# Attention, Fourier mixing and two MLPs on one core: a copy between two exponentials, two projection units side by side, transform products in another place, and an earlier parting of halves

### What does this kernel compute?

```python
def phi(x):
    proj = np.einsum('bhsd,df->bhsf', x, w_phi)
    proj = proj - np.max(np.abs(proj), axis=-1, keepdims=True)
    return np.concatenate([np.exp(proj), np.exp(-proj)], axis=-1)
q_p, k_p = phi(q), phi(k)
kv = np.einsum('bhsf,bhsd->bhfd', k_p, v)
z = np.sum(k_p, axis=2)
x = num(q_p, kv) / (den(q_p, z) + 1e-6)             # heads side by side: (B, S, 512)
u = x + np.real(np.fft.fft(np.fft.fft(x, axis=1), axis=2))
x = u + np.maximum(norm(u) @ w_ch1, 0.0) @ w_ch2     # first MLP
out = x + np.maximum((norm(x) * g_ln) @ w_ch1b, 0.0) @ w_ch2b   # second MLP
```

### What was edited?

Pair 0's second kv copy is placed between the two exponentials of pair 1's q. In slots 2 to 13 unit 3 moves behind the fourth transpose, next to unit 4. Step A's S0 and C0 (first half), or S1 (second half), stand directly behind the units, before the numerators of the first head. In block 1 of the MLP the parting of the next tile's first rows and the two middle hidden tiles move ahead of the third weight part, and on VectorE the two low hidden parts move ahead likewise.

```diff
-    def act_exp(act, g, which):
+    def act_exp(act, g, which, halves=(0, 1)):
...
-        for f, sc in ((0, 1.0), (1, -1.0)):
+        for f in halves:
             nc.scalar.activation(feat[which][:, :, FEAT * f:FEAT * (f + 1)], shift[which][:, :, :],
-                                 ACT.Exp, scale=sc).then_inc(exd[which], 1)
+                                 ACT.Exp, scale=(1.0, -1.0)[f]).then_inc(exd[which], 1)
@@ pe_slot
         pe_kv(pe, l, 1)
-        pe_unit(pe, g, 3)
+        if g >= XT_SLOT:
+            pe_unit(pe, g, 3)
...
         pe_transpose(pe, l, 4)
+        if g < XT_SLOT:
+            pe_unit(pe, g, 3)
         pe_unit(pe, g, 4)
         if g == XT_SLOT:
             pe_xT(pe, 4)
             pe_xT(pe, 5)
-        if a_ is not None and a_[1] == 0:
-            pe_stepA(pe, a_[0], "S0")
+        if a_ is not None:
+            for name in (("S0", "C0"), ("S1",))[a_[1]]:
+                pe_stepA(pe, a_[0], name)
         if b_ is not None and not early:
             pe_stepB(pe, b_, "Q0")
             pe_stepB(pe, b_, "Q1")
         pe_num(pe, l, 0)
-        if a_ is not None:
-            pe_stepA(pe, a_[0], ("C0", "S1")[a_[1]])
@@ act_mlp
             if g == 1:
                 act_std(act, 1)
                 act_w2_hi(act, 1)
+                act_halves(act, 1, 0)
+                act_hid(act, 1, "22")
+                act_hid(act, 1, "21")
...
             if g + 1 < NP:
                 act_w1_hi(act, g + 1, 3)
-            act_hid(act, g, "22")
-            act_hid(act, g, "21")
+            if g > 1:
+                act_hid(act, g, "22")
+                act_hid(act, g, "21")
             if n == 0 and nxt:
                 act_std(act, i + 1)
-            if g == 1:
-                act_halves(act, 1, 0)
-            elif next_tile(g) is not None:
+            if g > 1 and next_tile(g) is not None:
                 act_join(act, i + 1, next_tile(g))
@@ dve_mlp
                 dve_w2_lo(dve, 1)
+                dve_hid_lo(dve, 1, "22")
+                dve_hid_lo(dve, 1, "21")
...
-            dve_hid_lo(dve, g, "22")
-            dve_hid_lo(dve, g, "21")
+            if g > 1:
+                dve_hid_lo(dve, g, "22")
+                dve_hid_lo(dve, g, "21")
@@ scalar engine's list, slot 1
-            act_exp(act, 1, "q")
+            act_exp(act, 1, "q", (0,))
             act_kv_copy(act, 0, 1)
+            act_exp(act, 1, "q", (1,))
             act_exp(act, 1, "k")
```

### What does the profiler show before the change?

The page is one execution under the profiler, slowest core; times in us unless marked ns, Lnnn a source line. Parts: engine busy times, 40 slices in busy tenths (PEclk is TensorE's granted clock), DMA queues, the critical chain, the costliest instruction groups (busy, mean ns, idle before and its releaser), DMA issues.

```text
span 1025.8 us, 17118 instructions
## 1 busy us (share of the span) xinstructions
PE 1014.4 (99%) x6028; PEld 940.9 (92%) x6028; DVE 655.7 (64%) x1156; ACT 591.5 (58%) x1036; POOL 368.4 (36%) x364
## 2 busy tenths in 40 slices
PE   8999999999999999999999999999999999999998
PEld 7999999999989989989999999999999999999897
DVE  5576777798976458556595565855567555674443
ACT  6566566676655546555556566566565565644341
POOL 5523433244153235143351334432353322631210
PEclk9899999999999999999999999999999999999999
DMA  6233121220143322323223322223214223132202
GB/s 160 56 90 82 46 71 39 67 48 13 58 121 100 97 62 78 96 65 98 73 67 98 84 73 71 93 73 104 82 63 155 72 83 103 62 123 83 62 1 62
DMA packets 101314, 80.32 MB, mean 78 GB/s; under 512 B 56944, under 2 KB 81776, under 8 KB 101232
## 3 DMA queue, kind: packets, MB, share of 16 engines
q1 hardware_dynamic: 100992, 78.91, 27.0%
q10 hardware_dynamic: 240, 0.33, 0.1%
HBM read 66.10 MB, written 4.72 MB: 69 GB/s over the span
## 4 chain that ended last, share of the span: by engine, by line
PE 91%; ACT 2%; DVE 2%; DMA 1%; POOL 1%; issue 1%; SPq 1%; DVEq 0%; ACTq 0%; POOLq 0%
PE bank L1186 37%; PE bank L1163 33%; PE bank L407 6%; PE bank L420 5%; PE bank L365 4%; PE bank L390 3%; PE bank L661 2%; PE bank L681 1%; DMA rawqk<-qkT 1%; PE bank L359 1%; PE bank L425 1%; DMA xT_high_halves<-xn 0%; ACT feat_q L504 0%; SPq L571 0%; DVE xall L548 0%
## 5 line engine op out<-in xcount | busy, mean ns | idle before, releaser
L1186 PE MATMUL bank<-w2op,hid 128*128 128x512 f32 x1728 | 423.3, 390 | 0.0
L1186 PEld LDWEIGHTS bank<-w2op,hid 128*128 128x128 f32 x1728 | 321.7, 188 | 53.4 <-issue 0.3
L1163 PE MATMUL bank<-x_T,w1op 128*128 128x384 f32 x1152 | 209.7, 337 | 1.9 <-ACT part_a L1429 1.9
L1163 PEld LDWEIGHTS bank<-x_T,w1op 128*128 128x128 f32 x1152 | 202.7, 189 | 6.0 <-issue 2.2
L1163 PE MATMUL bank<-x_B,w1op 128*128 128x384 f32 x864 | 173.5, 336 | 0.0
L1163 PEld LDWEIGHTS bank<-x_B,w1op 128*128 128x128 f32 x864 | 154.4, 188 | 11.4
L1358 POOL TENSOR_TENSOR w_sums<-st_w 128x256 f32<-128x256 f32 x48 | 49.2, 1025 | 224.4 <-DVE w1op L1394 220.6
L1474 DVE SCALAR_TENSOR_TENSOR hid<-part_s,hid 128x384 fp32r<-128x384 f32 x141 | 98.1, 722 | 37.3 <-ACT hid L1470 37.2
L1326 POOL TENSOR_TENSOR x_sums<-xraw 128x256 f32<-128x256 f32 x30 | 22.3, 764 | 199.1 <-ACT xraw L1278 124.4
L1415 DVE TENSOR_TENSOR w2op<-st_w,w2op 128x1024 fp32r<-128x1024 f32 x48 | 63.1, 1315 | 46.1 <-ACT w2op L1411 46.0
L1470 ACT ACTIVATE hid<-part_s 128x384 fp32r<-128x384 f32 x141 | 73.3, 524 | 31.1 <-DVE part_s L1444 31.1
(11 more groups left out here) (181 smaller groups left out, 1620.3 us busy)
## 6 DMA issues: line engine op xcount, KB each, us to landing
st_w<-w1a SPq DMA_DIRECT2D x24, 512.0 KB, 3.4
st_w<-w2a SPq DMA_DIRECT2D x24, 512.0 KB, 3.8
st_w<-w1b SPq DMA_DIRECT2D x24, 512.0 KB, 3.4
st_w<-w2b SPq DMA_DIRECT2D x24, 512.0 KB, 3.7
v<-v SPq DMA_DIRECT2D x16, 256.0 KB, 3.2
out<-xall SPq DMA_DIRECT2D x16, 256.0 KB, 2.1
rawqk<-qkT SPq DMA_DIRECT2D x14, 288.0 KB, 4.1
rawqk<-qkT SPq DMA_DIRECT2D x14, 256.0 KB, 3.7
```

The costliest lines, as they stand in the source:

```text
L1163: last = nc.tensor.matmul(dst, w1op[g % 2][:, a, W1OP.index(w), c, :], xop[x][:, b, c, :], start=name in ("M2", "M1", "M7") and k_ == 0, s ...
L1186: last = nc.tensor.matmul(acc[t0 + t][:, :], hid[name, g % 2][:, x, P * t:P * (t + 1)], w2op[g % 2][:, y, j, :], start=first and k_ == 0, ...
```

### What were the times without the change?

| | before |
|---|---|
| median of 3 runs | 1019.73 us (1019.29 to 1024.27) |
| the profiled execution: time | 1027.85 us |
| its span | 1025.8 us |
| granted TensorE clock, mean | 0.993 |
| TensorE busy | 1014.4 us (99%) |
| VectorE busy | 655.7 us (64%) |
| ScalarE busy | 591.5 us (58%) |
| GpSimd busy | 368.4 us (36%) |
| TensorE's share of the chain that ended last | 91% |

### What happened to the run time?

New time over old: 0.9974, so close to no change.

| | before | after |
|---|---|---|
| median of 20 runs each | 1022.89 us (1019.29 to 1027.6) | 1020.1 us (1019.7 to 1020.64) |
| ratio, 95% interval | | 0.9974, [0.9965, 0.9984] |
| the profiled execution: time, span | 1027.85 us, 1025.8 us | 1020.56 us, 1018.5 us |
| mean granted clock of the profiled execution | 0.993 | 1.000 |

The change makes the kernel faster by 0.26%. Before, the executions scattered over 8 us; after, they lie within 1 us. The best of before (1019.29 us) is faster than any of after.

The account below looks back on a forecast made before the run. TensorE was taken to bound the kernel, busy 1014.4 of 1025.8 us. Waits summed to minus 2.3 plus 2.4 us, nothing; with 1 us for the clock the forecast was 1018.6 us, range 1013.5 to 1021.5 us.

Parts of the forecast that it names:

- The kv copy: Pair 0's second kv copy, behind one exponential instead of two, ready when TensorE is: its 0.8 us wait goes, minus 0.8 us.
- The parting in the MLP: Parting of x into halves starts near 295.7 instead of 297.21 us, shrinking the 1.9 us wait for part_a by 1.5 us.
- New waits behind S0 and in slot 14: C0 waits for row 288's placing in slots 8 and 12, S1 for a transpose copy in 14: plus 0.8 us each.
- Unit 3 beside unit 4: Moving unit 3 itself on TensorE should be neutral.
- The clock: Half speed after both waits, worth about 5 and 1.7 us; median run thought to lack the larger drop: 1 us taken.

### Why was the prediction right, and where its terms were off?

The forecast was 1018.6 us (1013.5 to 1021.5), most likely within 0.5% of before. Measured were 1020.1 us against 1022.89 us before, a ratio of 0.9974 [0.9965, 0.9984].

The main cause of the gain is TensorE's clock. In the kernel before, TensorE waits 0.8 us for the second kv copy in slot 1, and in the profiled execution the granted clock stands at half speed behind it, from about 24 to 34 us. Over all versions that keep this wait, on three chips, 57 of 82 executions had a mean clock of 0.998 or less; over those that remove or fill it, 2 of 85. A fall in the MLP alone gives 0.998 too, as one profile shows; 0.997 or less had 52 of the 82 and none of the 85. The rate differs by chip: a mean clock of 0.998 or less had 21 of 35 executions of the kernel before on the first, 9 of 9 on the second, 11 of 14 on the third. With the MLP's wait already gone, an execution with the fall took 1022.8 us and one without it 1019.05 us: 3.75 us. The changed kernel never falls, and all its executions lie within 1 us.

That the time came out near the forecast is in part luck, as errors cancelled. With the clock at its upper level throughout, the kernel before takes 1019.66 us. With the kv copy and the MLP's parting moved it takes 1019.4 us, with unit 3 moved as well 1018.11 us, and with the step A products too 1020.1 us. That is minus 0.3, minus 1.3 and plus 2.0 us, where the forecast had minus 2.3, 0 and plus 2.4 us. The figures are from different chips, so that tenths are not to be trusted.

- **The kv copy: minus 0.8 us.** The wait went as forecast. With this step alone the median fell by 2.75 us (1023.32 to 1020.57), nearly all of it clock. At full clock it gave less than 0.8 us (fastest execution 1018.91 against 1019.39 us) or nothing (medians of the full-clock executions 1020.55 against 1019.66 us, with the MLP's varying wait in both). A wait of 0.5 to 0.8 us had come in at a transpose of slot 2, behind the late load of q and k of pair 3. With that load issued ahead of v's it was gone, and the kernel with both waits removed took 1018.4 in place of 1019.4 us.
- **The parting in the MLP: minus 1.5 us.** Measured from the MLP's start, the parting came 1.5 us sooner, as forecast. The wait for the first partial copy went altogether, 1.9 us in the profiled execution and not 1.5. Alone, the step lowered the median by 0.8 us (1022.56 against 1023.32), not clear of noise. Its effect was to end the scatter: the full-clock executions closed up from 1019.4 to 1022 us to within 0.1 us. The wait was 1.1, 1.3, 1.8 and 1.9 us in the profiles of four versions that keep it. Behind the two longer ones the clock fell to half for 3.4 us, behind the two shorter ones it did not. In the fastest executions the wait seems to be near zero; this is argued from the times, as no such execution was profiled.
- **New waits behind S0 and in slot 14: plus 0.8 us three times.** They are 0.9, 0.9 and 0.8 us, where the forecast said. Removing them (the placing of row 288 first, S1 of slot 14 back) gave 2.5 us, so the sum was sized right. Its parts were not: between the starts of products the first two cost 1.1 us each and the third 0.2 us, as a wait of 0.75 us in slot 15 went with S1's move.
- **Unit 3 beside unit 4: neutral.** This step failed: it gains 1.3 us (1019.4 to 1018.11 us). About 0.8 us of it are passages between kinds of product, above all the one from kv products to a unit, which costs some 0.06 us and is saved in each of 12 slots. It lies in no list of waits and must be read from the distances between starts. The rest lies in short waits of single slots.
- **The clock: 1 us.** This was the mis-sized term. From three runs of before, two at 1019.5 us and one at 1024.3 us, it was taken that the median execution has no fall. In a larger set 21 of 35 executions had a mean clock of 0.998 or less, and over 20 runs the median of before was 1022.89 us and not 1019.73. Against the full-clock level of before (1019.66 us) the changed kernel is not faster but 0.4 us slower; against its median it is 2.8 us faster.
- The forecast time came out 1.5 us low, since the sum treated the removed waits at full worth and started from a low median. The terms as written give 1018.8 us and not 1018.6 us, which changes nothing.

That the idle time was needed for the fall was tested: with seven useless transposes in the 0.8 us, and the numerators as late as ever, the clock stayed at 1.00 in the stretch where it had been 0.50. No gain in time over the kernel before is shown for that version. Its median (1021.85 us) stayed some 2 us above the full-clock level. Its profile has the MLP's wait at 1.8 us, and ahead of the MLP it keeps pace with the kernel that has the copy alone, so the 2 us probably lie in that wait. Why one wait lets the clock fall and another does not stays open: a wait of 0.77 us at a transpose of slot 2, in the kernel with the kv copy and the MLP's parting moved, left it at 1.00.

### What carries over to other kernels?

Ask what a short wait of TensorE does to the clock before asking what it costs itself: 0.8 us of waiting stood ahead of a loss of 3.75 us in some six executions out of ten. Look into the trace for it, as other waits of the same length here did nothing to the clock. Judge such a change by the whole distribution of times and clocks, not by the median of three runs. When work is moved ahead on TensorE, follow the bank it writes to back to its last reader on that engine's own list, and move that reader too.

### What did the hardware show unexpectedly?

- A wait of 0.82 us came ahead of a halved granted clock (2.4 to 1.2 GHz), and filling or removing it kept the clock up. But not every execution of one program fell: 21 of 35 on the first chip have a mean clock of 0.998 or less. The Trainium skill, "TensorE: Matmul & The Clock Gate", section "What's actually happening", says that the gate's observation is not aligned with the kernel's start; the scatter over executions agrees with that, though no run shows that it is the reason.
- The first projection matmul behind another kind of product had 0.20 us to its successor's start and all others 0.12 us, at full clock. The product ahead of it had less than usual, though (0.08 and not 0.11 us for a kv product, 0.03 and not 0.11 us for a transpose), so that the passage cost 0.06 us behind kv products and nothing behind transposes.
- TensorE's waits of 0.9 us before C0, among products of 256 and 288 columns, lowered no clock: the mean stayed at 0.999 or above in 29 executions of the changed kernel. Nor did one of 0.77 us among products of 65 to 130 columns in slot 2, or waits of 1.1 and 1.3 us in the MLP, where 1.8 and 1.9 us did.
